# Attention chunk output: the state matmuls behind the probs matmuls instead of between them

**Profiler page.** How to read it: one execution, slowest core, us unless ns; L and a number is a source line. 1 busy time by engine, 2 the same in 40 slices (tenths; PEclk the granted TensorE clock), 3 DMA queues, 4 the chain that set the end, 5 groups by cost and what they waited for, 6 DMA issues and landing times.

```text
span 1171.3 us, 19755 instructions
## 1 busy us (share of the span) xinstructions
PE 1090.3 (93%) x5925; PEld 878.9 (75%) x5926; DVE 709.6 (61%) x696; ACT 598.4 (51%) x970; POOL 720.7 (62%) x531
## 2 busy tenths in 40 slices
PE   5669999999999999999999999957999999999995
PEld 4557777777777777777777788755888888888884
DVE  2988687667766776767677777574244242544221
ACT  3756666566755676567665766623234142344121
POOL 2578889677976797778777799932343342444111
PEclk9889999999999999999999999968999999999998
DMA  9602110211012101120111000323451431541100
GB/s 246 191 1 54 28 28 36 46 37 27 37 27 52 29 36 27 27 54 36 27 27 27 26 11 1 144 108 118 164 180 48 169 131 72 186 165 35 55 21 21
DMA packets 103466, 80.67 MB, mean 69 GB/s; under 512 B 81660, under 2 KB 81916, under 8 KB 103424
## 3 DMA queue, kind: packets, MB, share of 16 engines
q1 hardware_dynamic: 95088, 61.27, 18.7%
q0 software_dynamic: 4880, 12.59, 3.2%
q10 hardware_dynamic: 3456, 6.29, 1.4%
HBM read 69.65 MB, written 13.89 MB: 71 GB/s over the span
## 4 chain that ended last, share of the span: by engine, by line
PE 87%; DVE 5%; POOL 2%; issue 2%; ACT 2%; SPq 0%; DMA 0%; ACTq 0%; DVEq 0%; POOLq 0%
PE bank L524 22%; PE bank L534 22%; PE bank L652 14%; PE bank L674 14%; PE bank L505 3%; PE bank L508 3%; PE bank L483 2%; DVE x_lo L1051 2%; PE bank L661 2%; PE bank L473 2%; PE bank L556 1%; PE bank L636 1%; PE bank L499 1%; PE bank L549 1%; POOL work L922 1%
## 5 line engine op out<-in xcount | busy, mean ns | idle before, releaser
L1059 DVE RECIPROCAL work<-work 128x256 f32<-128x256 f32 x192 | 331.2, 1738 | 99.5 <-POOL work L922 99.5
L922 POOL TENSOR_TENSOR work<-work 128x512 f32<-128x512 f32 x96 | 144.7, 1507 | 81.1 <-ACT work L756 81.1
L534 PE MATMUL bank<-wout_hi,g_hi 128*128 128x512 f32 x384 | 159.3, 415 | 11.5 <-issue 9.0
L534 PE MATMUL bank<-wout_lo,g_hi 128*128 128x512 f32 x384 | 152.9, 398 | 0.0
L534 PE MATMUL bank<-wout_hi,g_lo 128*128 128x512 f32 x384 | 151.1, 394 | 0.0
L982 POOL DMA_INDIRECT out<-e_y_sb,slot_token x29 | 29.7, 1023 | 192.3 <-ACT e_y_sb L874 191.2
L927 POOL TENSOR_TENSOR work<-work 128x512 f32<-128x512 f32 x96 | 135.9, 1415 | 14.3 <-ACT work L764 13.8
L934 POOL TENSOR_TENSOR g_lo<-work,g_hi 128x512 fp32r<-128x512 f32 x96 | 125.4, 1307 | 8.1 <-ACT g_hi L771 8.1
L930 POOL TENSOR_TENSOR work<-work 128x512 f32<-128x512 f32 x96 | 125.8, 1310 | 7.5
L652 PE MATMUL bank<-w_parts,x_hi 128*128 x464 | 123.3, 398 | 2.9 <-DVE x_lo L1245 2.9
L1069 DVE TENSOR_TENSOR work<-work 128x512 f32<-128x512 f32 x96 | 104.6, 1090 | 33.0 <-POOL work L930 30.5
(11 more groups left out here) (163 smaller groups left out, 1900.5 us busy)
## 6 DMA issues: line engine op xcount, KB each, us to landing
raw<-in_moe_w SPq DMA_DIRECT2D x16, 2048.0 KB
x_scratch<-tile_rows ACTq DMA_DIRECT2D x24, 256.0 KB, 2.2
qkv<-in_q SPq DMA_DIRECT2D x20, 256.0 KB, 3.2
qkv<-in_k SPq DMA_DIRECT2D x20, 256.0 KB, 4.0
qkv<-in_v SPq DMA_DIRECT2D x20, 256.0 KB, 4.3
win_raw<-in_moe_w_in SPq DMA_DIRECT2D x8, 512.0 KB, 8.9
wout_raw<-in_moe_w_out SPq DMA_DIRECT2D x8, 512.0 KB, 7.4
first_qkv<-in_q SPq DMA_DIRECT2D x4, 256.0 KB, 4.1
```

The source lines that it names most:

```text
L534: t = nc.tensor.matmul(acc[c][:], gt[:, f % 2, cs], wt[:, f, :], start=(f == 0 and n == 0), stop=(f == FT - 1 and n == 2))
L922: nc.gpsimd.tensor_tensor(h_den[:, s], h_den[:, s], h_q2[:, s], ALU.add).then_inc(den_ready, 1)
L1059: nc.vector.reciprocal(den, den).then_inc(recip_done, 1)
```

**Timings so far.**

| | us |
|---|---|
| median of 3 runs | 1173.35 (1173.28 to 1174.67) |
| profiled execution, span | 1171.3 |
| TensorE matmul busy | 1090.3 (93%) |
| TensorE weight load busy | 878.9 (75%) |
| GpSimd busy | 720.7 (62%) |
| VectorE busy | 709.6 (61%) |
| ScalarE busy | 598.4 (51%) |

**Reference program.**

```python
def _attn_ref(q, k, v):                     # (4, 8, 768, 64)
    gamma = 1.0 - 2.0 ** (-5.0 - np.arange(H, dtype=np.float32))
    scale = 1.0 / np.sqrt(D)
    state = np.zeros((B, H, D, D), dtype=np.float32)
    for t in range(S):
        state = gamma[None, :, None, None] * state + np.einsum('bhd,bhe->bhde', k[:, :, t], v[:, :, t])
        y[:, :, t] = scale * np.einsum('bhd,bhde->bhe', q[:, :, t], state)
    return y

def _moe_ref(x, w_in, w_out, a, b):         # x (3072, 512), w_in (512, 2048)
    h = x @ w_in
    P = a[0] + a[1] * h + a[2] * h ** 2 + a[3] * h ** 3
    Q = 1.0 + np.abs(b[0]) * np.abs(h) + np.abs(b[1]) * h ** 2
    return (P / (Q + 1e-06)) @ w_out

# _moe2_ref: each of the 3072 rows goes through relu(x @ w1[e]) @ w2[e] of its expert e, times its gate
```

**Patch.** In `output`, the eight probs matmuls of a chunk (two for each pair of heads) now follow the update matmuls directly; then comes the wait for the placed state, and then the four state matmuls, which accumulate on top. The flags that open and close the accumulation are set accordingly: the first pair's probs matmuls open the bank, each in its half of the partitions, and the last state matmul closes it.

```diff
                 t.then_inc(update_ready, 1)
+                for p in range(PAIRS):
+                    for o in range(2):
+                        nc.tensor.matmul(bank[1][o * D:(o + 1) * D, p * P:(p + 1) * P], src[:, 2, 2 * p + o, :],
+                                         probs[:, o, p, :], start=(p == 0), stop=False, skip_group_check=True)
                 pe.wait_ge(bd_ready, opened(at(g, 2 * GC, 2 * c + 2)))
                 for p in range(PAIRS):
-                    cols = slice(p * P, (p + 1) * P)
-                    nc.tensor.matmul(bank[1][:, cols], state_bd[:, p, :], qT[:, p, :], start=True, stop=False,
-                                     skip_group_check=True)
-                    for o in range(2):
-                        t = nc.tensor.matmul(bank[1][o * D:(o + 1) * D, cols], src[:, 2, 2 * p + o, :],
-                                             probs[:, o, p, :], start=False, stop=True, skip_group_check=True)
+                    t = nc.tensor.matmul(bank[1][:, p * P:(p + 1) * P], state_bd[:, p, :], qT[:, p, :], start=False,
+                                         stop=(p == PAIRS - 1), skip_group_check=True)
                 t.then_inc(y_ready, 1)
```

**Estimate beforehand.** TensorE was taken to bound groups 1 to 5. From 1173.35 us, 24 for twenty calls and 1 for the opening came off and 2 for waits came back: 1150.5 us, range 1145.5 to 1158.

**Effect.** Change in run time: -2.4%.

The changed kernel takes 1147.32 us (median of 4 runs, 1141.64 to 1154.64), the kernel before 1174.01 us (4 runs, 1173.28 to 1175.94). The ratio is 0.976, with a 95% interval of 0.974 to 0.979: faster by 2.4%, or 27 us at the medians. The profiled execution of the changed kernel has a span of 1139.8 us, against 1171.3; it is the fastest of its four.

The account below looks back on a forecast made before the run.

Parts of the forecast that it names:

- the stretch: Output calls of groups 1 to 5, 85 to 645 us: TensorE, busy 549 of 560 us, bounds them.
- The price of a border: Full-width to half-width changes in output calls: 0.17 us each, from a pair's 0.79 us against 0.45.
- The number of borders: Per output call: eight before, one after; seven removed at 0.17 save 1.2 us, 24 us over twenty calls.
- The waits for the low half of x: TensorE's six waits, 14.5 us in all, do not shrink with the change and take 2 us back.
- The opening: Its four output calls sit among waits for loads and other engines; 1 us saved for all of them.
- The rival: Output calls: missing 0.34 us is accumulation's price in any order; waits grow 3 us, to 1176 us; slower given 0.03.

Follow-up runs that it names:

- the second ones: Both kernels, the one before and the changed one, profiled once more unchanged; spans 1174.0 us before and 1141.1 us changed.

**Why the prediction was right, and where it was off.**

**The cause.** The kernel became faster because TensorE loses time, about 0.17 us on average, each time it goes from full-width matmuls (128 output partitions) to half-width ones (64) or back, called a border here, and the new order has one border in an output call where the old one had nine. A call is measured from the start of the update to the start of the `mm2` behind it (the border from `mm1` into the update lies ahead of it and is the same in every order). Eight traces of five orders agree:

| order in the call | borders | length of a call (us) | distance of neighbouring calls (us) |
|---|---|---|---|
| before: state and probs alternating by pair | 9 | 3.76 | 24.07 |
| staggered: a pair's probs behind the next pair's state matmul | 7 | 3.42 | 23.73 |
| all state matmuls, then all probs matmuls | 3 | 2.73 | 23.03 |
| the change: all probs, then all state matmuls | 1 | 2.40 | 22.69 |
| order of before, state matmuls cut into half-width ones | 1 | 2.36 | 22.66 |

(3.76 - 2.40) / 8 = 0.17 us a border. Every order has exactly one more border into full width than out of it, so these calls fix the price of going out and back together, 0.34 us, and 0.17 us is its half; how it divides between the two directions is not shown. The last row settles the cause: with the old alternation kept, but every matmul of half width, the kernel took 1143.9 us, against 1176.1 us for the kernel before beside it. It is not the alternation that costs, but the change of width. The Trainium skill, "TensorEngine Tiling (Array Packing)", section "Tiling Modes" (Key Properties), says that changing the tiling mode, and not just the tile, drains TensorE. The traces agree in that each such change costs time, 0.17 us on average here.

**What bounds the stretch.** That TensorE bounds groups 1 to 5 was read from its busy time, 549 of 560 us, with GpSimd next at 439. This was right: 1.37 us came out of each call and 21.9 us out of the sixteen calls between `mm1` of group 1 and `mm1` of group 5, so nothing was given back there.

**The price of a border.** It was read as 0.17 us, from the loader's idle time and from a pair's 0.79 us against 0.45 us without borders. The size was right; with all of the call at half width, a pair measured 0.44 us. Two readings behind it were looser than they looked. The 0.06 us for a half-width record came from the scores matmuls, which take half of the input rows and not half of the output partitions; the half-width state and probs records then measured 0.055. And the loader idles 0.17 us only where the work goes back to full width, so that it equals half of the 0.34 us does not show what one border costs.

**The number of borders.** The step that was off is this count. The prediction counted eight in a call before and one after, seven removed, 1.2 us a call and 24 us for twenty. In the old call they are: update to state 1, state to probs 4, probs to state 3, probs to `mm2` 1, so nine; eight go, which measured 1.37 us a call, 27.4 us for twenty.

**The waits for the low half of x.** `mm1` waits six times for the part of its input that VectorE computes as the low half of x, and the prediction let these waits take 2 us back. In the groups they grew from 8.3 to 8.6 us for the five together, which the 21.9 us above already contain for four of them. The sixth, in the opening, grew from 6.25 to 10.46 us, but the first `mm2` behind it started 2.7 us earlier all the same (67.53 against 70.24).

**The opening.** The prediction counted 1 us for its four calls. That the wait for the placed state stands later brings nothing: with it put back ahead of the probs matmuls, the kernel took 1147.6 us, against 1147.3 without that. The first `mm2` started 2.7 us earlier in one pair of traces and 2.0 in the other, and 1.3 to 3.4 us earlier in the other orders, without following their borders: the order with seven borders had it earliest, at 66.84 us. How much of this is the change's and how much is the meeting of VectorE and GpSimd told below is open.

**The sum.** 1150.5 us was forecast with 1145.5 to 1158 as the range, and 1147.3 measured. The saving of the medians is 26.7 us, within 1 us of what the twenty calls give by themselves (27.4). The forecast had it at 23 because of the border not counted (3.4 us) and the 2 us given back, less the 1 us for the opening. That 26.7 and 27.4 lie so close is in part chance. In the first traces the kernels differ by 31.5 us: 2.7 up to the first `mm2`, 5.0 from there to `mm1` of group 1 (its four calls), 21.9 in the middle, 1.9 behind; in the second ones by 32.9: 2.0, 4.7, 21.9 and 4.3. So the stretch that holds all twenty calls gave 26.9 and 26.6 us. The last part moves with the clock granted to TensorE behind the groups: over all traces it is longest (522.4 us) where the clock was lower for longer. The total moves with it too: the four executions of the changed kernel took 1141.6, 1145.1, 1149.5 and 1154.6 us at mean clocks of 0.974, 0.971, 0.965 and 0.964 of full speed. In the other orders the total does not close as well. The staggered order saves 0.34 us a call, 6.8 us in twenty, and measured 1162.4 us against 1176.1; of the 7 us beyond, 3.4 stand in its trace as the earlier first `mm2`, and the rest is not explained. For that reason the causes were told apart by the distance of calls in the trace and not by the total.

**The rival.** The strongest case against the change was that the missing time is the price of accumulating in a bank, paid in any order. The changed order accumulates just as much and takes 2.40 us a call, so it does not hold. Nor does its variant, that accumulating on what was just written costs the time: with another pair's matmul put between but seven borders left, a call still took 3.42 us of 3.76; with the order as before but all of half width, 2.36.

**What to carry to other kernels.**

Where TensorE is the limit, look in the timeline for matmuls of different output width that alternate, and read them from start to start against a long run of the same record: here a pair took 0.79 us in place of 0.44. Group them by width, put the half-width group next to the neighbour of half width and the full-width group next to the full-width one, or, as in the kernel of 1143.9 us, cut the full-width matmuls into halves, which cost nothing here. Count each border, those to what stands ahead and behind too; the gain is price times count.

**What was not expected of the hardware.**

**Halves are no dearer than wholes.** With the state matmuls cut in halves, their records take 0.055 us each (0.22 for the four of a pair, 357.77 to 357.99 us in that trace), so a 128x128 matmul costs 0.22 us as two half-width ones, against 0.21 to 0.23 in one piece (eight records in 0.91 us in the changed kernel, 612.58 to 613.49).

**VectorE's small operations ran about four to six times slower while GpSimd was in its chain.** The lines of VectorE that prepare the routing bias, in the opening, first of the kernel before and then of the changed one:

```profile
56.57 0.36 DVE L1108 TENSOR_TENSOR bias_term<-is_modality,mod_bias_sb 128x192 f32<-128x192 f32 x1
56.96 1.34 DVE L1112 TENSOR_TENSOR bias_sb<-bias_sb,bias_term 128x192 f32<-128x192 f32 x1
58.34 1.15 DVE L1105 TENSOR_SCALAR is_modality<-modality_f 128x24 f32<-128x24 f32 x1
```

```profile
55.33 0.36 DVE L1108 TENSOR_TENSOR bias_term<-is_modality,mod_bias_sb 128x192 f32<-128x192 f32 x1
55.72 0.36 DVE L1112 TENSOR_TENSOR bias_sb<-bias_sb,bias_term 128x192 f32<-128x192 f32 x1
56.11 0.18 DVE L1105 TENSOR_SCALAR is_modality<-modality_f 128x24 f32<-128x24 f32 x1
```

The same addition takes 1.34 us in one and 0.36 in the other, the same comparison 1.15 and 0.18. GpSimd was in its chain for the rational activation in the first (an operation of 1.51 us from 56.58), and waited in the second:

```profile
57.89 1.28 POOL L922 TENSOR_TENSOR work<-work 128x512 f32<-128x512 f32 x1 [5.27 <-ACT work L756]
```

So the eight operations ended at 62.3 us before and at 57.1 after. The reciprocals, on which the first `mm2` waits, followed at once before (62.30) and after a wait for GpSimd in the changed kernel (59.28), so 3.0 of the 5.2 us came through. The Trainium skill, "SBUF — State Buffer", section "SBUF: two separate sides", says that VectorE and GpSimd share a port pair, which a VectorE operation wants when it has two inputs in SBUF or runs in a two-port mode, and that one engine holds it for a whole instruction while the other is blocked. The long durations fit that, though no run here isolates it.
